# First u Gelu ahead of a normalised high part, one gated low part moved forward, value tile 0 in two passes

## The edit

Three things are changed. ScalarE's order around the u products: the high part of normalised tile 2 is made after the Gelu of `u` 0, no longer after that of `h` 4. VectorE's order in the mixing: the low part of gated chunk 2 is made ahead of the work on `vs` 3, no longer after `turn` 3 (in the last batch, after `vs` 3). And `v` 0: the 64 padding columns of the high part of tile 0 now hold the low part of its 64 tokens, two passes make both halves, and ScalarE's copy of one half and VectorE's addition of the other put the values together. Tokens are in partitions 64 to 127 of the tile.

```diff
-    VHAT_AFTER = {("gelu", 2): 0, ("gelu", 3): 1, ("gelu", 4): 2, ("u", 1): 3, ("u", 2): 4}
+    VHAT_AFTER = {("gelu", 2): 0, ("gelu", 3): 1, ("u", 0): 2, ("u", 1): 3, ("u", 2): 4}
...
 # ScalarE
-                        nc.scalar.activation(xT[:, HI, :, P * j:P * (j + 1)],
-                                             src(U)[:, :].rearrange("p (c n) -> p c n", c=DC), ACT.Copy,
+                        o = PAD if j == 0 else 0
+                        nc.scalar.activation(xT[:, HI, :, P * j + o:P * (j + 1)],
+                                             src(U)[:, :].rearrange("p (c n) -> p c n", c=DC)[:, :, o:P], ACT.Copy,
                                              scale=gnorm_c[:, 0:1]).then_inc(xT_hi, 1)
+                    elif kind == "v" and j == 0:
+                        nc.scalar.activation(vals[PAD:P, j, :], src(U)[PAD:P, 0:VW], ACT.Copy).then_inc(v_half, 1)
...
 # VectorE
+                    if lo == 0:
+                        u.wait_drained(dve, part, ("v", 0))
                     u.wait_drained(dve, part, ("v", hi - 1))
...
                     elif kind == "x":
                         dve.wait_ge(xT_hi, count(part + 1, NT, j + 1))
-                        give(nc.vector.scalar_tensor_tensor(
-                            out=xT[:, LO, :, P * j:P * (j + 1)],
-                            in0=ps[u.slot(part, U)][:, :].rearrange("p (c n) -> p c n", c=DC),
-                            scalar=gnorm_c[:, 0:1], in1=as_f32(xT[:, HI, :, P * j:P * (j + 1)]),
-                            op0=ALU.mult, op1=ALU.subtract), U)
+                        o = PAD if j == 0 else 0
+
+                        for dst in ([xT[:, HI, :, 0:PAD]] if j == 0 else []) + [xT[:, LO, :, P * j + o:P * (j + 1)]]:
+                            last = nc.vector.scalar_tensor_tensor(
+                                out=dst, in0=ps[u.slot(part, U)][:, :].rearrange("p (c n) -> p c n", c=DC)[:, :, o:P],
+                                scalar=gnorm_c[:, 0:1], in1=as_f32(xT[:, HI, :, P * j + o:P * (j + 1)]),
+                                op0=ALU.mult, op1=ALU.subtract)
+                        give(last, U)
...
+                    elif U == ("v", 0):
+                        dve.wait_ge(v_half, part + 1)
+                        if part == 0:
+                            nc.vector.memset(vals[0:PAD, 0, :], 0.0)
+                        give(nc.vector.tensor_tensor(vals[PAD:P, 0, :], ps[u.slot(part, U)][0:PAD, 0:VW], vals[PAD:P, 0, :],
+                                                     ALU.add), U)
...
                     elif kind == "vs":
...
+                        if j == FC - 1:
+                            gated_low(j - 1)
                         if j >= 2:
...
-                        if 1 <= j < FC - 1 or (j == FC - 1 and part == B - 1):
+                        if 1 <= j < FC - 1:
                             gated_low(j - 1)
                     elif kind == "turn":
...
                         nc.vector.transpose(qT_uT[:, j, PAD:SP], q_blocks[:, j, :]).then_inc(q_turned, 1)
-                        if j == FC - 1:
-                            gated_low(FC - 2)
...
 # TensorE, "v"
-                        finish(split_product([dst(U)[:, 0:VW]], lambda h, c: xT[:, h, c, P * j:P * (j + 1)],
-                                             [lambda h, c: wv_s[:, h, c, :]], range(DC)), U)
+                        if j == 0:
+
+                            x = dst(U)[:, 0:VW]
+                            for c in range(DC):
+                                for h in (HI, LO):
+                                    last = nc.tensor.matmul(x, xT[:, HI, c, 0:P], wv_s[:, h, c, :], start=c == 0 and h == HI,
+                                                            stop=c == DC - 1 and h == LO)
+                            finish(last, U)
+                        else:
+                            finish(split_product([dst(U)[:, 0:VW]], lambda h, c: xT[:, h, c, P * j:P * (j + 1)],
+                                                 [lambda h, c: wv_s[:, h, c, :]], range(DC)), U)
```

More of the change, by code:

```diff
@@ L339, in moe_chain @@
         xT_hi = sem("xT_hi")
+        v_half = sem("v_half")
         gate_dif = sem("gate_dif")
```

## What the kernel has to compute

```python
kv = einsum('bhsd,bhse->bhde', k, v); out = einsum('bhsd,bhde->bhse', q, kv)
x = out / sqrt(mean(out * out, -1) + 1e-6) * g_norm          # (8, 576, 512)
# four experts, the two best logits of x @ w_gate weight them:
q, k, v = x @ wq[e], x @ wk[e], x @ wv[e]                    # causal softmax attention, 64 wide
y = sum_e w_e * softmax(causal(q @ k.T / 8)) @ v @ wo[e]
h = gelu_tanh(y @ w_in); u, v = h[..., :512], h[..., 512:]
v_n = (v - mean(v)) / sqrt(var(v) + 1e-6) * g_ln
v_s = einsum('ts,bsd->btd', w_sg, v_n) + b_sg[None, :, None]
out = y + (u * v_s) @ w_out
```

## The kernel as it stood

| what | value |
|---|---|
| median of 3 runs | 828.53 us |
| the profiled execution's own time / its span | 827.14 / 825.4 us |
| PE (TensorE matmul) | 806.5 us busy, 98%, 6653 instructions |
| PEld (weight load) | 730.1 us busy, 88% |
| DVE (VectorE) | 489.1 us busy, 59%, 1276 instructions |
| ACT (ScalarE) | 374.3 us busy, 45%, 845 instructions |
| POOL (GpSimd) | 193.3 us busy, 23%, 246 instructions |
| granted TensorE clock | 1.0 |

### Profiler output for the unedited kernel

One profiled execution on the slowest core, in us unless ns is written; L12 is line 12 of the kernel. 1 busy time (PEld: TensorE's weight loads), 2 busy tenths in 40 slices (PEclk: granted clock), 3 DMA queues, 4 the chain that ended last, 5 costly groups with the idle time before them and its releaser, 6 DMA issues.

```text
span 825.4 us, 16919 instructions
## 1 busy us (share of the span) xinstructions
PE 806.5 (98%) x6653; PEld 730.1 (88%) x6653; DVE 489.1 (59%) x1276; ACT 374.3 (45%) x845; POOL 193.3 (23%) x246
## 2 busy tenths in 40 slices
PE   7999999999999999999999999999999999999998
PEld 6888989989899898988989889898989989898896
DVE  3868655675537855487444864458553685547840
ACT  2766423663345633466134652356323663255621
POOL 1631332013310233002330123301341013310220
PEclk9999999999999999999999999999999999999999
DMA  9856023030222205040050400404013000100001
GB/s 270 236 132 157 2 51 79 15 103 1 55 69 60 57 2 115 14 116 1 2 108 15 116 1 21 108 2 116 1 40 83 2 2 1 45 26 2 1 1 64
DMA packets 117406, 47.29 MB, mean 57 GB/s; under 512 B 94352, under 2 KB 110736, under 8 KB 117328
## 3 DMA queue, kind: packets, MB, share of 16 engines
q1 hardware_dynamic: 117328, 46.21, 22.4%
HBM read 35.19 MB, written 9.44 MB: 54 GB/s over the span
## 4 chain that ended last, share of the span: by engine, by line
PE 84%; DVE 9%; ACT 3%; DMA 1%; issue 1%; POOL 0%; SPq 0%; DVEq 0%; ACTq 0%
PE w L1048 30%; PE t L1048 25%; PE t L1109 7%; PE w L1079 6%; PE t L1094 5%; PE t L1195 3%; PE t L1180 2%; PE w L1262 2%; PE t L1203 2%; PE w L1094 2%; DMA vin<-in_v_dram 1%; DVE bn L858 1%; DVE big L873 1%; DVE staged L868 1%; DVE squares L887 1%
## 5 line engine op out<-in xcount | busy, mean ns | idle before, releaser
L1048 PE MATMUL w<-wsgT_s,big 128*128 128x288 f32 x768 | 107.6, 296 | 0.0
L1048 PE MATMUL t<-big,wqk_s 128*128 128x288 f32 x768 | 106.0, 296 | 1.0 <-DVE wsgT_s L936 0.9
L1048 PEld LDWEIGHTS w<-wsgT_s,big 128*128 128x128 f32 x768 | 104.2, 189 | 0.0
L1048 PEld LDWEIGHTS t<-big,wqk_s 128*128 128x128 f32 x768 | 102.6, 188 | 1.5 <-DVE wsgT_s L936 1.1
L1048 PE MATMUL w<-wout_s,big 128*128 128x512 f32 x396 | 99.2, 399 | 0.9
L597 POOL TENSOR_TENSOR yT<-squares,yT 128x256 fp32r<-128x256 f32 (+1 forms) x32 | 22.4, 701 | 318.4 <-ACT yT L729 318.4
L830 DVE CUSTOM_DVE_ANT_0 w<-w,causal 128x64 f32<-128x64 f32 (+4 forms) x160 | 75.0, 518 | 34.5 <-PE w L1079 33.7
L1048 PEld LDWEIGHTS w<-wout_s,big 128*128 128x128 f32 x396 | 72.9, 188 | 17.8 <-DVE big L873 2.3
L743 ACT ACTIVATE big<-work 128x576 fp32r<-128x576 f32 x32 | 22.0, 687 | 111.9 <-POOL work L624 96.4
L575 POOL TENSOR_TENSOR rms_inv<-ss,neg_half 128x8 f32<-128x8 f32 x40 | 65.7, 1643 | 3.1
L1003 DVE SCALAR_TENSOR_TENSOR work<-w,gln_c,bias_t 128x576 f32<-128x576 f32 x32 | 26.2, 818 | 67.8 <-PE w L1048 67.2
(11 more groups left out here) (134 smaller groups left out, 1439.3 us busy)
## 6 DMA issues: line engine op xcount, KB each, us to landing
kin<-in_k_dram SPq DMA_DIRECT2D x8, 1024.0 KB, 6.4
vin<-in_v_dram SPq DMA_DIRECT2D x8, 1024.0 KB, 9.3
out_dram<-work SPq DMA_DIRECT2D x32, 256.0 KB, 2.1
qin<-in_q_dram SPq DMA_DIRECT2D x112, 72.0 KB, 2.4
staged_win<-in_moe_w_in_dram SPq DMA_DIRECT2D x4, 512.0 KB, 6.0
vin<-in_moe_w_sg_dram SPq DMA_DIRECT2D x4, 288.0 KB, 3.8
kin<-in_k_dram SPq DMA_DIRECT2D x8, 128.0 KB, 2.9
vin<-in_v_dram SPq DMA_DIRECT2D x8, 128.0 KB, 6.9
```

The costliest lines, as they stand in the source:

```text
L1048: last = nc.tensor.matmul(o, stationary(hs, c), mv(hm, c), start=c == of[0] and p == 0, stop=c == of[-1] and p == len(PASSES) - 1)
```

## Expected

TensorE, busy for 98% of the span, was taken to bound the kernel. The terms summed as 828.5 - 5.1 (Gelu) - 4.1 (value tile) + 3.2 (low part) = 822.5 us, range 819.3 to 825.8.

## On the chip

Faster: a run takes 1.1% less time than it did.

The changed kernel took 818.27 us (median of 4 runs, 817.36 to 820.82), the kernel before 828.43 us (826.81 to 828.95). That is 10.2 us less by the medians. The ratio on record is 0.9886 with a 95% interval of 0.9858 to 0.9914, which is 9.4 us.

What follows compares the result with a forecast made beforehand.

Steps and rivals of the forecast that it cites:

- Gelu: ScalarE, u products: put ahead of tile 2's high part, it removes TensorE's stop before the third u product, 5.1 us off.
- the sum of the row of waits: TensorE's stops before the third u product, once a batch, 5.1 us over 8 batches, all taken off.
- Value tile: Value tile 0: eight matmuls instead of twelve, about 0.128 us each, 0.51 us a batch, 4.1 us off in 8.
- Low part moved forward: VectorE, mixing: gated low part ahead of the last scaling loses about 0.45 us in each of 7 batches, +3.2 us.
- The first half of its chain: Mixing: low part pushes scaling from 507.38 to 507.96, last transpose ends at 510.44 not 509.86, attention product waits until 510.5.
- The failed step: Behind the attention product: it ends at 511.65, where before the next product could start at 511.17; about 0.45 us lost.
- The way to a slower kernel: 0.58 us delay passes through squares, roots, transposes to next batch's input: 12.2 us lost, about 831.5; slower by over 0.3%: 0.04.

## Afterwards

### Why the prediction was too cautious

The forecast was 822.5 us (819.3 to 825.8), that is 6.0 us less than before; 818.27 us were measured, 10.2 us less. The direction was right in all three parts, two of the sizes were not: the Gelu was put 1.9 us too low, and the low part moved forward was charged 2.3 us too much. The value product, put 0.6 us too high, took some of this back. **The main cause of the measured gain is the Gelu of the first `u` product, put ahead of the high part of tile 2 on ScalarE: with that alone the kernel took 820.06 us against 828.47 us, and by the trace it gives 7.0 of the 10.2 us.** By the trace, too, the value product in two passes gives 3.5 us, and the low part moved forward takes 0.9 us back. That is 9.6 us; of the rest, 0.3 us is an earlier start of the first value product, which varied from run to run, and for the last 0.3 us no cause is shown.

*Gelu: 5.1 us forecast, 7.0 us measured. Mechanism right, size off.* The prediction said that TensorE stops before the third `u` product until the Gelu of the first has freed the bank; that this Gelu stands on ScalarE behind a copy which waits for its input; and that put ahead it would be done before TensorE wants the bank. All three were seen. With the Gelu alone put ahead the `u` products ran as one piece of 42 matmuls, and with that copy cut to two columns in the old order only half of the time came back (0.42 of 0.83 us a batch), so the waiting for input weighs as much as the copy. The mis-sized term is the 5.1 us, the sum of the row of waits. That row counts idle time from the end of the matmul before, and such ends are drawn late: in a typical batch 18 matmuls started at 582.46 and were drawn as 2.55 us long, but at the spacing of the 42 uninterrupted ones (5.60 us, 0.133 us each) they hold TensorE for 2.40 us. The gap shown was 0.60 us, the loss 0.83: 0.15 us hidden under the drawn end, and 0.07 us in the 24 matmuls after the stop, which took 3.27 us instead of 3.20. The Trainium skill, Perfetto Trace Analysis, section Tensor Engine Instruction (MATMUL, LD_WEIGHTS), says that the profiler estimates a matmul's end and does not observe it. By that rule the gap before a matmul is no measure of what it cost, and the stretch from start to start in these traces agrees, with 0.83 against 0.60 us.

*Value tile: 4.1 us forecast, 3.5 us measured.* The forecast took 0.128 us for each of four matmuls, or 0.51 us a batch; value product 0 takes 1.05 us instead of 1.53, or 0.48 us, which is 3.8 us in 8 batches. The eight that are left take 0.131 us each, not 0.128; what makes the difference is open. The other 0.3 us are lost in the first batch, where the scores come sooner and then stop, by the order in the trace until VectorE has written the last queries and keys; no run tested this. That the split copy and the addition would hide behind the scores was right: with this part alone the kernel took 823.84 us, and in the other seven batches the scores and what follows kept their spacing of 0.78 to 0.79 us.

*Low part moved forward: +3.2 us forecast, +0.9 us measured. This step failed.* The first half of its chain was right. The low part of gated chunk 2 now runs before the scaling of the last mixing product and holds it up, the last transpose ends later, and the attention product starts 3.32 us after the first output product instead of 2.85: +0.47 us, where +0.54 was forecast. The failed step is the next. It let the product behind the attention product wait for the drawn end of that one, at 511.65, and set this against 511.17, where the last low part ended before. The 1.13 us of the attention product is its drawn length; the product behind it can start 0.88 us after it. Before, it started 1.26 us after it, as it waited for the last low part. That wait of 0.38 us goes away, because the low part in question no longer stands in front of the last one. The true account is +0.47 - 0.38 = 0.09 us a batch where 0.45 was forecast, and the drawn tail of 0.25 us (1.13 less 0.88) is most of the error of 0.36 us. With this part alone the kernel took 829.36 us against 828.47 (ratio 0.9991 to 1.0024); with this part undone in the changed kernel 818.49 us against 818.27. Only the trace resolves so little: the batches are 0.04 to 0.09 us longer. The forecast also left the last batch out, as it has no transposes. There the delayed scaling still holds up the second output product, whose bank it empties, and the first two output products take 3.10 us instead of 2.80: +0.3 us. With the low part cut to two columns in the old place the wait of 0.38 us was gone and none came in its stead.

*The way to a slower kernel*, a delay that passes on through squares, roots and transposes into the next batch, did not come about: in the run with the low part alone the periods from batch to batch were 0.04 to 0.07 us longer, but for the last, in which the granted clock fell for a while.

### What to carry to other kernels

Where the bounding engine's instruction ends are modelled, price a wait or a removed instruction by the distance from start to start of its neighbours in two places, one stopped and one running through, and not by the idle time in brackets or by an instruction's drawn length. When work is moved ahead in an in-order queue, follow both waits that it takes part in: what it now delays, and what no longer stands behind it. The net may be far smaller than either: here 0.09 us of 0.47 and 0.38. A small instruction whose input comes late is worth moving behind one whose input is ready, even if it is short: here two columns still cost 0.41 us of 0.83.

### What the runs showed of the hardware

A short stop of TensorE was sometimes followed by a second loss nearly as large. In the last batch of all eight traces TensorE stops for 2.04 to 2.06 us until ScalarE has finished with the bank of a score product. In two of the eight the granted clock fell just behind it. Stretches of TensorE in the kernel with the low part alone (stretch, us, busy with instructions, granted clock, DMA share, GB/s):

```profile
755.00:760.00 5.00, 3.05 (x34) 1.00 0.01 3
760.00:765.00 5.00, 4.89 (x36) 0.66 0.01 3
765.00:770.00 5.00, 5.00 (x46) 1.00 0.00 0
```

The same stretches in the kernel before:

```profile
755.00:760.00 5.00, 2.94 (x34) 1.00 0.01 3
760.00:765.00 5.00, 5.00 (x64) 1.00 0.01 3
765.00:770.00 5.00, 5.00 (x48) 1.00 0.00 0
```

The mean of 0.66 over 5 us is a mixture of the two levels: cut into stretches of 1 us, the granted clock is 1.00 up to 760 us, 0.93 in the next stretch, 0.50 (1.2 GHz) from 761 to 764, 0.86 in the one after, and 1.00 (2.4 GHz) again from 765. 36 instead of 64 matmuls were begun. The last period between mixing products took 98.21 us instead of 96.51, so that the drop cost about 1.6 us. The run with two columns of the high part shows the same (0.76 in the stretch of the stop, 0.90 behind it; last period 97.73 us). Six of the eight traces have the same stop without a drop, so that the stop alone does not bring it; what decides was not tried. It is of the size of all that was at stake in the low part's place, and it is why the stretches, not the single times, carry the small terms here.
